# Bucketed attention, experts and channel mix: other banks and slots, and another order of the first transfers

### What does this kernel compute?

```python
def attention(q, k, v, proj):              # proj: 64 x 6
    bucket = lambda x: sum(2**n * (x @ proj > 0)[..., n] for n in range(6))
    s = q @ k.T / 8;  s[bucket(q)[:, None] != bucket(k)[None, :]] = -1e9
    return softmax(s) @ v
def experts(x, w_gate, wq, wk, wv, wo):    # causal attention per expert
    w = softmax over the two largest of x @ w_gate
    return sum(w[e] * (causal_softmax(x@wq[e] @ (x@wk[e]).T / 8) @ (x@wv[e]) @ wo[e]) for e in range(4))
def channel_mix(x, mu_k, mu_r, w_k, w_v, w_r):
    prev = x shifted by one token
    k = relu((mu_k*x + (1-mu_k)*prev) @ w_k);  v = (k*k) @ w_v
    return sigmoid((mu_r*x + (1-mu_r)*prev) @ w_r) * v
```

### Which lines change?

Seven edits stand in one diff.

- Lead-in: the high part of the first head goes to its own place in `early` (`first_hl`), so that the transfer of the low part into `qhl[0]` need not wait for those that read the high part; VectorE copies q's half over (`first_q_hi`). VectorE negates the hash ahead of the first low part. ScalarE's queue, not SyncE's, moves k's bit rows.
- First pair: VectorE takes the second half of the transposed tile in all slots but 3 and 11, before in the even slots only.
- Last pair: the spread moves from slots 2 and 3 to slots 4 and 5.
- Experts: the first two chunks of the channel mix's input (NOW) are made in slots 3 and 4 of the last group, before 6 and 7, and blended in 6 and 7, before 7 and 8; the third and fourth stay.
- Experts, step LAST: the O products rotate through four banks, before two.
- Channel mix: r goes to three banks, one per tile, before two.

```diff
@@ -245,6 +245,8 @@
             bits_out = sem("bits_out")
+            first_q_hi = sem("first_q_hi")
+            first_hl = early[:, 2 * S:3 * S]
             den_ready = sem("den_ready")
@@ -267,7 +269,7 @@
-                return () if p < 1 else (2, 3) if p == PAIRS else (2,)
+                return () if p < 1 else (4, 5) if p == PAIRS else (2,)
@@ -307,15 +309,15 @@
-            def turned_by_act(s, half):
-                return half == 0 or s % 2 == 1
+            def turned_by_act(p, s, half):
+                return half == 0 or (s in (3, SLOTS - 1) if p == 0 else s % 2 == 1)
             def per_step(pick, by=1):
                 return Count({p: pick(p) for p in STEPS}, by=by, passes=LOOPS)
             def turned_list(p, by_act=None):
                 got = [(s, half) for s in range(SLOTS) if turns(p, s) for half in range(2)]
-                return [c for c in got if by_act is None or turned_by_act(*c) == by_act]
+                return [c for c in got if by_act is None or turned_by_act(p, *c) == by_act]
...
@@ -429,6 +431,16 @@
                     qhl_, khh_, qm_, klm_, lo_ = [t[n][:, :].bitcast(F32) for t in (qhl, khh, qm, klm, lo)]
+                    if p < 0:
+                        sp.wait_ge(bits_done, n_bit(p, h, i))
+                        sp.dma_start(bit_rows[n], bits[:, :].bitcast(F32)).then_inc(bits_out, 16)
+                        sp.wait_ge(lo_done, n_split(p, h, i))
+                        sp.dma_start(klm_[low], lo_[low]).then_inc(operands_moved[n], 16)
+                        sp.dma_start(qhl_[low], lo_[up]).then_inc(bits_moved[n], 16)
+                        sp.wait_ge(bits_out, n_out(p, h, i))
+                        apart = bit_rows[n].rearrange("(c r) n -> r c n", r=QD)
+                        sp.dma_start(qm_[bit].rearrange("r (c n) -> r c n", c=NQ), apart[bit]).then_inc(bits_moved[n], 16)
+                        return
                     if p >= 0:
@@ -530,6 +542,8 @@
+                        if (p, h) == (0, 0):
+                            pe.wait_ge(first_q_hi, 1)
                         src = p if h == 1 else p - 1
...
@@ -675,13 +689,18 @@
                 act.activation(sbias[:, 0, :], scale_qk[:, :], ACT.Exp)
-                split_hi_part(-1, 1, 0)
+                act.wait_ge(qk_loaded[0], 32)
+                act.activation(first_hl, qk[0][:, :], ACT.Copy, scale=scale_qk[:, :]).then_inc(hi_done, 1)
                 act.wait_ge(hi_done, n_split(-1, 1, 0))
-                first = [t[0][:, :].bitcast(F32) for t in (qhl, khh, qm)]
-                act.dma_start(first[1][0:D], first[0][D:P]).then_inc(k_moved[0], 16)
-                act.dma_start(first[1][D:P], first[0][D:P]).then_inc(k_moved[0], 16)
+                first = first_hl.bitcast(F32)
+                act.dma_start(khh[0][0:D, :].bitcast(F32), first[D:P]).then_inc(k_moved[0], 16)
+                act.dma_start(khh[0][D:P, :].bitcast(F32), first[D:P]).then_inc(k_moved[0], 16)
                 act.wait_ge(qm_zeroed, 1)
-                act.dma_start(first[2][D:P], first[0][0:D]).then_inc(operands_moved[0], 16)
+                act.dma_start(qm[0][D:P, :].bitcast(F32), first[0:D]).then_inc(operands_moved[0], 16)
+                act.wait_ge(bits_out, n_out(-1, 1, 0))
+                k_rows = bit_rows[0].rearrange("(c r) n -> r c n", r=QD)[2 * NB:4 * NB]
+                act.dma_start(klm[0][0:2 * NB, :].bitcast(F32).rearrange("r (c n) -> r c n", c=NQ),
+                              k_rows).then_inc(bits_moved[0], 16)
                 run_steps(act, step)
...
@@ -785,13 +804,16 @@
                 dve.wait_ge(scale_ready, 2)
-                split_lo_part(-1, 1, 0)
                 dve.wait_ge(hash_loaded, 32)
                 dve.tensor_scalar(hash_f[0:D, NB:2 * NB], hash_f[0:D, 0:NB], -1.0, None, ALU.mult).then_inc(hash_ready, 1)
                 dve.tensor_scalar(hash_f[D:P, 2 * NB:3 * NB], hash_f[D:P, 3 * NB:4 * NB], -1.0, None,
                                   ALU.mult).then_inc(hash_ready, 1)
                 dve.wait_ge(bit_const, 2 + 3 * NQ)
+                dve.wait_ge(hi_done, n_split(-1, 1, 0))
+                dve.scalar_tensor_tensor(out=lo[0][:, :], in0=qk[0][:, :], scalar=scale_qk[:, :],
+                                         in1=first_hl.bitcast(F32), op0=ALU.mult, op1=ALU.subtract).then_inc(lo_done, 1)
                 keep_bits(-1, 1, 0)
+                dve.tensor_copy(qhl[0][0:D, :], first_hl[0:D, :]).then_inc(first_q_hi, 1)
                 run_steps(dve, step)
@@ -910,8 +932,8 @@
                       **{(LAST, 9 + n): [6 + n] for n in range(LOT_V - 6)}}
-            NOW_AT = {(LAST - 1, NT): 0, (LAST - 1, NT + 1): 1, (LAST, 1): 2, (LAST, 2): 3}
-            BLEND_AT = {(g, s + 1): c for (g, s), c in NOW_AT.items()}
+            NOW_AT = {(LAST - 1, 3): 0, (LAST - 1, 4): 1, (LAST, 1): 2, (LAST, 2): 3}
+            BLEND_AT = {(LAST - 1, NT): 0, (LAST - 1, NT + 1): 1, (LAST, 2): 2, (LAST, 3): 3}
@@ -1012,8 +1034,15 @@
+            def spare_bank(g, s):
+
+                n = s - store_at(LAST)[1] - 1
+                return turned[n % 4 - 2][:, :] if g == LAST and n % 4 >= 2 else score[s % 2][:, 1, :]
+
             def last_spare(g, s):
+                if g == LAST and s - store_at(LAST)[1] - 1 >= 2:
+                    return (g, spares_of(g)[s - 4]) if s - 4 in spares_of(g) else None
                 got = [(f, c) for f in E_STEPS for u, c in spares_of(f).items() if (f, u) < (g, s) and u % 2 == s % 2]
@@ -1193,7 +1222,7 @@
                 def fill_spare(g, s, c):
-                    bank = score[s % 2][:, 1, :]
+                    bank = spare_bank(g, s)
                     if last_spare(g, s):
@@ -1301,7 +1330,7 @@
                             act.copy(xT[:, (g // 2 - 1) * DC + m, 1 + a * HALF:1 + (a + 1) * HALF],
-                                     score[s % 2][:, 1, 0:HALF]).then_inc(out_kept_act, 1)
+                                     spare_bank(g, s)[:, 0:HALF]).then_inc(out_kept_act, 1)
                         if (g, s) in WO_AT:
@@ -1433,7 +1462,7 @@
                             dve.tensor_copy(xT[:, (b - 1) * DC + m, 1 + a * HALF:1 + (a + 1) * HALF],
-                                            score[s % 2][:, 1, 0:HALF]).then_inc(out_kept, 1)
+                                            spare_bank(g, s)[:, 0:HALF]).then_inc(out_kept, 1)
                         for n in LOT_AT.get((g, s), []):
@@ -1459,7 +1488,8 @@
-            r_bank = [turned[0], turned[1]]
+            r_bank = [turned[0][:, 0:DM], turned[1][:, 0:DM], score[1][:, 1, 0:DM]]
+            assert OT == 3
             v_bank = [side, mixed]
@@ -1577,6 +1607,8 @@
                             pe.wait_ge(relu_done, d_k(p, f - 4, i))
+                        elif p > 0 and f == 3:
+                            pe.wait_ge(sig_exp, d_t(p - 1, OT - 1, i))
                         elif p > 0:
@@ -1592,11 +1624,12 @@
                     for t in range(OT):
-                        g = p * OT + t
-                        if g >= 2:
-                            pe.wait_ge(sig_exp, d_t(*divmod(g - 2, OT), i))
+                        if t == OT - 1:
+                            pe.wait_ge(relu_done, d_k(p, FC - 1, i))
+                        elif p > 0:
+                            pe.wait_ge(sig_exp, d_t(p - 1, t, i))
                         w = slice(t * P, (t + 1) * P)
-                        product(r_bank[g % 2][:, 0:DM],
+                        product(r_bank[t],
                                 [(m_h[m][1][:, c, w], m_l[m][1][:, c, w], wr_h[:, c, :], wr_l[c])
@@ -1650,7 +1683,7 @@
                             act.wait_ge(res_free[what], i * 32 + 16 * (1 + p))
-                            act.activation(res[:, what, :], r_bank[(p * OT + what) % 2][:, 0:DM], ACT.Exp,
+                            act.activation(res[:, what, :], r_bank[what], ACT.Exp,
                                            scale=-1.0).then_inc(sig_exp, 1)
```

More of the change, by code:

```diff
@@ L359, in wait_turned @@
             def wait_turned(eng, p, s, half, i):
-                if turned_by_act(s, half):
+                if turned_by_act(p, s, half):
                     eng.wait_ge(probT_act, n_turn_by[True](p, (s, half), i))
@@ L653, in step @@
                         for half in range(2):
-                            if turns(p, s) and turned_by_act(s, half):
+                            if turns(p, s) and turned_by_act(p, s, half):
                                 act.wait_ge(turn_done, n_turn(p, (s, half), i))
@@ L748, in step @@
                         for half in range(2):
-                            if turns(p, s) and not turned_by_act(s, half):
+                            if turns(p, s) and not turned_by_act(p, s, half):
                                 dve.wait_ge(turn_done, n_turn(p, (s, half), i))
```

### What does the profiler show before the change?

The page is one execution under the profiler, slowest core; times in us unless marked ns, Lnnn a source line. Parts: engine busy times, 40 slices in busy tenths (PEclk is TensorE's granted clock), DMA queues, the critical chain, the costliest instruction groups (busy, mean ns, idle before and its releaser), DMA issues.

```text
span 554.0 us, 9685 instructions
## 1 busy us (share of the span) xinstructions
PE 535.5 (97%) x3270; PEld 428.6 (77%) x3270; DVE 386.3 (70%) x809; ACT 337.7 (61%) x730; POOL 19.5 (4%) x36
## 2 busy tenths in 40 slices
PE   7889999999999999999999999989999999999997
PEld 6677767677777777588877988758978978988986
DVE  2787777777777777643656458667899993992581
ACT  2787778777777777835676555666755740830410
POOL 2000000000000000110040101010100000000000
PEclk8999999999999999999999999999999999999999
DMA  6665546555555544124222421105221001001001
GB/s 171 175 148 140 146 124 155 140 142 141 142 141 142 141 115 142 39 62 92 58 57 58 122 66 26 37 6 163 63 76 38 20 1 58 1 1 57 1 0 58
DMA packets 28026, 47.97 MB, mean 87 GB/s; under 512 B 4612, under 2 KB 14168, under 8 KB 27864
## 3 DMA queue, kind: packets, MB, share of 16 engines
q1 hardware_dynamic: 27592, 46.74, 32.0%
q10 hardware_dynamic: 400, 0.79, 0.6%
HBM read 20.72 MB, written 4.76 MB: 46 GB/s over the span
## 4 chain that ended last, share of the span: by engine, by line
PE 72%; DVE 12%; ACT 7%; issue 4%; DMA 3%; SPq 1%; POOL 0%; DVEq 0%; ACTq 0%
PE mixed L577 11%; PE turned L557 9%; PE score L544 7%; PE score L1566 6%; PE score L545 5%; PE score L1082 5%; PE mixed L1566 5%; PE side L1566 4%; PE turned L1566 4%; PE mixed L1082 3%; PE mixed L1189 2%; PE turned L1164 2%; DVE sq L1696 2%; DVE sq_l L1702 2%; PE side L1082 2%
## 5 line engine op out<-in xcount | busy, mean ns | idle before, releaser
L731 DVE TENSOR_REDUCE smin<-score 128x1 f32<-128x768 f32 x96 | 91.8, 956 | 35.0 <-PE score L545 31.7
L642 ACT ACTIVATE prob<-score,sbias,ssc 128x768 f32<-128x768 f32 x96 | 95.3, 993 | 13.2 <-DVE sbias L734 10.6
L656 ACT COPY probT<-turned 128x384 f32<-128x384 f32 x144 | 63.7, 477 | 37.1 <-PE turned L557 37.0
L557 PE MATMUL turned<-ident,prob 128*128 128x128 f32 x576 | 78.7, 272 | 0.7 <-ACT probT L656 0.6
L544 PE MATMUL score<-arena 128*128 128x384 f32 x192 | 74.4, 387 | 3.5 <-ACT prob L642 3.2
L557 PEld LDWEIGHTS turned<-ident,prob 128*128 128x128 f32 x576 | 68.3, 140 | 5.5 <-issue 1.7
L577 PE MATMUL mixed<-probT,v_nat 128*64 128x384 f32 x360 | 68.0, 499 | 0.0
L545 PE MATMUL score<-arena 128*128 128x384 f32 x192 | 64.8, 338 | 0.0
L544 PEld LDWEIGHTS score<-arena 128*128 128x128 f32 x192 | 36.0, 188 | 34.9 <-issue 28.2
L1288 ACT ACTIVATE e_prob<-score,e_smin 128x128 f32<-128x128 f32 (+5 forms) x48 | 30.5, 636 | 23.6 <-DVE e_smin L1392 23.2
L1710 DVE RECIPROCAL res<-res 128x512 f32<-128x512 f32 x12 | 40.2, 3354 | 0.4
(11 more groups left out here) (171 smaller groups left out, 1043.7 us busy)
## 6 DMA issues: line engine op xcount, KB each, us to landing
arena<-arena SPq DMA_DIRECT2D x45, 192.0 KB, 3.3
arena<-early SPq DMA_DIRECT2D x32, 192.0 KB, 3.4
early<-early SPq DMA_DIRECT2D x32, 192.0 KB, 3.0
qk<-in_qT_dram SPq DMA_DIRECT2D x16, 192.0 KB, 3.5
v_nat<-in_v_dram SPq DMA_DIRECT2D x8, 384.0 KB, 3.2
out_dram<-res SPq DMA_DIRECT2D x12, 256.0 KB, 2.0
qk<-in_kT_dram SPq DMA_DIRECT2D x15, 192.0 KB, 3.7
rinv_b<-rinv_rows_d SPq DMA_DIRECT2D x28, 96.0 KB, 2.7
```

The costliest lines, as they stand in the source:

```text
L557: ins = pe.transpose(turned[half][:, j * P:(j + 1) * P], prob[s % 2][:, half, j * P:(j + 1) * P], ident[:, :])
L642: act.activation(prob[s % 2][:, :, :], score[s % 2][:, :, 0:HALF], ACT.Exp, bias=sbias[:, s % 2, :], scale=ssc[:, s % 2, :], accum_out=ssu ...
L656: act.copy(*turned_copy(p, s, half)).then_inc(probT_act, 1)
L731: dve.tensor_reduce(smin[:, b, :], score[b][:, :, 0:HALF], AX.XY, ALU.min).then_inc(min_ready, 1)
```

### How long did it take before?

| | before |
|---|---|
| three runs | 555.26 us median (555.08 to 556.2) |
| profiled execution, its own time | 555.84 us |
| its span | 554.0 us |
| TensorE busy (PE) | 535.5 us, 97% |
| VectorE (DVE), ScalarE (ACT) busy | 386.3 us, 337.7 us |
| lead-in, 0 to 13.4 us: PE, DVE, ACT busy | 9.4, 3.8, 3.4 us |
| first pair, 13.4 to 35.5 us: PE, DVE, ACT busy | 18.2, 17.5, 17.9 us |
| 389 to 428 us (channel mix, first half): PE, DVE, ACT busy | 38.7, 35.8, 24.7 us |
| 509 to 554 us (last half and tail): PE busy | 41.8 us |

### What happened to the run time?

The edit hardly moved the run time (+0.18%).

The changed kernel takes 556.32 us (median of 19 runs, 555.8 to 558.81), the kernel before in the same session 556.15 us (19 runs, 555.08 to 556.66). The medians lie 0.2 us apart; the ratio over all runs is 1.0018, 95% interval 1.001 to 1.0025: slower by 1.0 us, where 3.0 us of gain were forecast. Eight of the 19 runs took 557.6 to 558.8 us at a mean granted clock of 0.993 to 0.996 and the other eleven 555.8 to 556.9 us at 0.999 or 1.0; the profiled execution (span 554.3 us, before 554.0 us) is one of the eleven, so its trace shows all but the part that comes with the clock.

What follows compares the result with a forecast made beforehand. TensorE was taken to bound the kernel, busy 535.5 of 554.0 us. The terms 1.3 + 0 - 0.6 + 1.2 + 0.2 + 0.9 sum to 3.0 us won, so 552.3 us, range 550.5 to 554.4.

Steps and rivals of the forecast that it cites:

- the early NOW: Last expert group: the only term for moving these parts sooner was a gain of perhaps 0.2 us from blending earlier.
- The lead-in: Start to first score: bits come about 1.0 us sooner and k's rows no longer queue (0.4 us); 1.3 us won.
- The six transposes: Before the first score: they keep TensorE awake, 1.47 us, and would run beside the split once the hash is negated early.
- The four banks: Expert stage, step LAST: four banks instead of two remove TensorE's waits for xT copies, 1.2 us won.
- The third r bank: Channel mix: three gate banks instead of two remove waits for the exponential, 0.9 us won.
- just behind: Channel mix: VectorE, busy 35.8 of 39 us between 389 and 428, stays just behind.
- The first pair: First pair of heads: three copies go from ScalarE to VectorE, which then sets the pace as often; 0 us.
- The spread: Last pair: a 0.5 us wait for GpSimd goes, 1.1 us of new idle comes; net loss 0.6 us.
- The strongest way to the other side: VectorE's copies stretch the first pair 1.5 us, the spread stalls 2 us, bit transfers gain nothing: 556.5 us; slower 0.07.

### Why was the prediction wrong?

**The main cause is the early NOW: its place was priced at +0.2 us, and it cost about 2.5 us.** NOW is two products that begin the first parts of the channel mix's input, one on ScalarE and one on VectorE for each part; the change makes them three slots sooner in the last expert group and blends the parts one slot sooner. The prediction gave the earlier blend a small gain, and put the earlier products at nothing without following what would stand behind them. With both put back the changed kernel falls from 556.32 to 553.73 us; moved alone, they raise the kernel before from 556.09 to 559.34 us. The step that failed counted the work and not the order: VectorE took up its program in order here, so its new wait for ScalarE's product (1.35 and 1.46 us) held up what stood behind it, the copy that frees a bank of TensorE and the e_pT copy, and TensorE stood 1.0 and 1.2 us for them. Both waits were over at 356.60 us, before the first early blend (357.99 us), so they come from the products and not from the blends. With ScalarE's half of the products early, and VectorE's half and the blends at their old places, the kernel took 554.11 us, and from the last group's first product with wo to the first early product of the channel mix it was 27.23 us, against 27.43 us with all put back and 29.74 us in the changed kernel: the loss is in VectorE's order.

**Most of the 1.0 us shows only in runs with a lower clock.** The eleven runs of the changed kernel with a mean clock of 0.999 or 1.0 take 556.2 us on average, 0.2 us more than the kernel before; the eight with 0.993 to 0.996 take 557.9 us, and these make the mean of all 1.0 us longer. In the run that only made NOW early, the granted clock fell to 0.5 (1.2 GHz) for 4 us after these waits and cost 1.6 us; none of the four runs with NOW put back has a clock below 0.999. That the fall sits at the same place in the eight runs is not shown by a trace of any of them, and a mean clock alone doesn't place it (0.997 in the profile of the kernel before comes from its lead-in, 8 to 11 us). What tips it is not shown either: the profiled execution of the changed kernel had the same waits and stayed at 1.00. The Trainium skill, "TensorE: Matmul & The Clock Gate", part 1, has the same two levels and names TensorE's recent activity as what sets them; the trace agrees with the levels (0.50 and 1.00 of 2.4 GHz).

**The lead-in, priced at 1.3 us, won nothing that can be measured.** Alone it gives 555.66 us, a ratio of 0.9996 (0.9986 to 1.0006). The mechanism up to the bits was right: they left 1.1 us sooner. Two steps failed. The prediction followed one chain, with 26 transposes in front of the first score; but the first score waits for the transferred bit rows as well, and with the new lead-in alone TensorE had ended its transposes and stood 2.50 us for them. This second path was there before: in a run with the old lead-in and only the four banks changed, TensorE stood 0.56 us for it. (The six transposes that were to keep TensorE awake did not hold its clock in the profile of the kernel before: it was 0.50 from 8 to 11 us.) And the prediction took the transfers as of fixed length. The bits went out among the three 192 KB moves of the first high part and took 3.4 us instead of 2.1 us, and k's rows on a queue of their own left only 0.2 us sooner (10.84 us, before 11.02 us): both kernels moved 2.0 MB at about 200 GB/s between 4 and 14 us. With the moves held back the bits landed in 1.63 us, and what stood behind them paid for it (first score at 18.0 us). The Trainium skill, "DMA: Bandwidth & Descriptors", section "Issuing engines are not separate DMA queues", says that transfers of all issuing engines run on the same 16 DMA engines and interleave; the trace agrees, with these 3.4 and 2.1 us.

**The four banks, priced at 1.2 us, were mis-sized both ways.** The eight products with wo take 2.0 us less. But by themselves the banks are worth nothing (ratio 1.0001, 0.9992 to 1.0011): TensorE only comes sooner to the third r product and waits there 1.6 us, before 0.3 us, for ScalarE to read the first r bank. **The third r bank, priced at 0.9 us**, removed that wait: with everything but the early NOW changed it is gone, and the kernel takes 553.73 us. About 0.9 to 1.1 us of new waiting for VectorE's low part of w_v took its own share. The third bank was not run alone. The prediction added the two as independent terms and had VectorE "just behind"; at this one place TensorE waited for it.

**The first pair**, with three copies given to VectorE, was right at 0 by the traces: from the first score to TensorE's first product with v it is 23.68 us, before 23.69 us. Neither it nor the spread was run alone. **The spread** was right in kind and too large: a loss of 0.6 us was forecast; from the first product with v of the last step to the last one it is 6.79 us against 6.53 us, so 0.26 us, since a wait of 0.66 us for ScalarE's copy replaced one of 0.47 us for GpSimd.

**The strongest way to the other side that the prediction gave, 556.5 us, lies 0.2 us from the measured median by luck.** Of its three parts only the bit transfers came true: the first pair was not stretched, the spread lost 0.26 us and not 2, and NOW isn't in it.

The sum by the starts of TensorE's work in the two traces: 0.04 us lost by the first score, 0.10 us won up to the last pair's step, 0.26 lost by the spread, 0.11 won up to the last expert group, 2.31 lost in that group by the early NOW, 1.99 won by the eight products and 0.18 in the channel mix. That makes 0.23 us, about the 0.3 us by which the profiled span grew; the runs with a lower clock make it 1.0 us. Without the early NOW the prediction would have been right in direction: 553.73 us, 2.4 us faster.

### What carries over to other kernels?

Before an operation is moved forward on an engine that has idle time, read what it waits for and what stands behind it in that engine's order. A wait of 1.35 us in front of a copy that frees a bank cost TensorE 1.0 us at the new place; a like wait of 1.03 us, also with such a copy behind it, cost it nothing at the old place, so look whether TensorE needs the bank then. Two bank waits in series aren't two terms of a sum; here removing the first moved 1.3 us of its 2.0 us to the second, so price the pair and then the next wait behind it. In a stretch where the transfers run back to back, an earlier issue can lose its gain to the others of that stretch, as the bits did here, so a transfer's length is to be taken from the company that it will have.

### What was not expected of the hardware?

In the run that only made NOW early, the granted clock of TensorE fell to half although no single idle stretch before it was longer than 1.2 us: between 350 and 357 us TensorE was busy 4.3 of 7 us, and then ran at 0.5 for about 4 us. In the changed kernel's profile it was busy 4.2 of the same 7 us, with the same waits, and stayed at 1.00, so much the same work can meet either clock. And a transfer of 36 KB (k's bit rows) took from 2.5 us (changed kernel) to 6.8 us (moves held back, among 768 KB of loads and behind three moves in its own queue).
